# First output step of a unit as seven half-width products instead of a plain product

## The diff under test

O step 0 of every unit moves from the plain steps to the seven-product steps. Its T sums use the first of the two buffers (`sums_buffer(0)` is `t_even`), so each first-half step that follows it uses the other buffer than before. The rounding of its T sums and their second pair are put into P step 2 (m == PLAIN), in ScalarE's and VectorE's queues. GpSimd's queue follows from the table of plain steps and has no line in the diff.

```diff
-    PLAIN_O = (0, 3, 7, 8, 10, 12, 14)
+    PLAIN_O = (3, 7, 8, 10, 12, 14)
     SUMMED_O = tuple(n for n in range(BOTH) if n not in PLAIN_O)
...
@@ ScalarE, both_subs, for m in range(PLAIN, PAIRS)
                     if nxt and m == VT_STEP:
                         hi_of_vt(t, 2)
                         hi_of_vt(t, 3)
+                    if m == PLAIN:
+                        hi_of_t(t, 0, w)
                     tanh_of(t, m, A_, w, nxt)
                     tanh_of(t, m, B_, w, nxt)
                     if not is_plain(t, m - 1):
...
@@ VectorE, both_subs, for m in range(PLAIN, PAIRS)
                     add_to_c(p_steps, p_summed, n, w, True)
+                    if m == PLAIN:
+                        second_t_of(t, 0, w)
                     if not is_plain(t, m - 1):
                         second_t_of(t, m - 1, w)
                     for i in BANK_ORDER:
                         g_of(t, m, i, w)
```

## The computation

```python
# q, k, v: (2, 6016, 256); x below has 12032 rows
attn = v @ softmax(normalised(k).T @ normalised(q) / tau)     # (2, 6016, 256)
x    = (sigmoid(x @ w_gate) * (x @ w_val)) @ w_out            # first MLP,  d_ff 1536
h    = x @ w2_in                                              # second MLP, d_ff 2048
g    = h - tanh(h)
out  = g @ w2_out                                             # (12032, 256)
```

## Baseline

| what | value |
|---|---|
| time, median of 3 | 2184.08 us (2183.9 to 2186.11) |
| the profiled execution's own time | 2185.36 us |
| its span in the profile | 2183.3 us |
| TensorE matmul busy (PE) | 2161.8 us, 99% of the span |
| VectorE (DVE) | 1521.9 us, 70% |
| ScalarE (ACT) | 1304.1 us, 60% |
| GpSimd (POOL) | 1449.6 us, 66% |
| TensorE granted clock | 0.999 |
| one subtraction of g from the up bank, L1812, VectorE | 0.68 us |
| one tanh of a block, L1327, ScalarE | 0.60 us |
| splitting of x2 sums, first starts of units 1 and 12 (L1789) | 217.4 and 2105.7 us, so 171.7 us a unit |

### Profiler output for the unedited kernel

How to read it: one execution, slowest core, us unless ns; L and a number is a source line. 1 busy time by engine, 2 the same in 40 slices (tenths; PEclk the granted TensorE clock), 3 DMA queues, 4 the chain that set the end, 5 groups by cost and what they waited for, 6 DMA issues and landing times. The chain is left out here.

```text
span 2183.3 us, 30634 instructions
## 1 busy us (share of the span) xinstructions
PE 2161.8 (99%) x10663; PEld 1849.3 (85%) x10663; DVE 1521.9 (70%) x2175; ACT 1304.1 (60%) x2088; POOL 1449.6 (66%) x1037
## 2 busy tenths in 40 slices
PE   9998999999999999999999999999999999999999
PEld 7887788888888888888998888888888888888998
DVE  6868776686686677677677577577667568568566
ACT  5655664665665675575575575476466466466554
POOL 1679875776676677577577577477577477667644
PEclk9999999999999999999999999999999999999999
DMA  9879767477467566567667557657647746746656
GB/s 332 296 251 325 274 239 226 159 262 216 158 228 228 180 238 216 193 224 262 197 229 257 194 189 244 190 180 259 191 155 254 204 147 230 236 142 229 236 160 188
DMA packets 328393, 481.09 MB, mean 220 GB/s; under 512 B 202544, under 2 KB 257584, under 8 KB 328240
## 3 DMA queue, kind: packets, MB, share of 16 engines
q1 hardware_dynamic: 319312, 443.52, 61.3%
q0 software_dynamic: 6352, 33.82, 4.1%
q10 hardware_dynamic: 2576, 1.80, 0.3%
HBM read 426.64 MB, written 52.43 MB: 219 GB/s over the span
## 5 line engine op out<-in xcount | busy, mean ns | idle before, releaser
L2040 PE MATMUL up<-vt_hi,ring 128*128 128x512 f32 (+1 forms) x1848 | 561.7, 385 | 0.0
L924 POOL TENSOR_TENSOR g_lo<-func_out,g_hi 128x512 fp32r<-128x512 f32 (+1 forms) x253 | 314.5, 1268 | 360.2 <-ACT g_hi L1252 358.3
L1723 DVE TENSOR_TENSOR held<-up,held 128x512 f32<-128x512 f32 (+1 forms) x204 | 138.2, 677 | 386.4 <-PE up L2040 385.9
L2040 PEld LDWEIGHTS up<-vt_hi,ring 128*128 128x128 f32 x1848 | 347.1, 188 | 62.7
L2040 PE MATMUL up<-x_hi,ring 128*128 128x512 f32 (+1 forms) x1296 | 396.5, 387 | 0.0
L2040 PE MATMUL acc<-g,ring 128*128 128x256 f32 (+3 forms) x1995 | 394.5, 337 | 1.9 <-POOL g L955 1.9
L2040 PE MATMUL up<-vt_lo,ring 128*128 128x512 f32 (+1 forms) x924 | 358.4, 388 | 0.7 <-DVE up L1737 0.5
L2040 PEld LDWEIGHTS acc<-g,ring 128*128 128x128 f32 x1995 | 321.3, 190 | 38.1 <-issue 3.0
L1252 ACT ACTIVATE g_hi<-func_out 128x512 fp32r<-128x512 f32 (+1 forms) x264 | 162.8, 623 | 226.1 <-DVE func_out L1760 187.5
L2040 PEld LDWEIGHTS up<-x_hi,ring 128*128 128x128 f32 x1296 | 244.4, 189 | 43.3
L2040 PE MATMUL up<-x_lo,ring 128*128 128x512 f32 (+1 forms) x648 | 251.7, 388 | 3.0 <-DVE func_out L1812 2.4
(11 more groups left out here) (300 smaller groups left out, 4187.0 us busy)
## 6 DMA issues: line engine op xcount, KB each, us to landing
ring<-w_sums SPq DMA_DIRECT2D x175, 896.0 KB, 6.0
ring<-u_records SPq DMA_DIRECT2D x132, 896.0 KB, 6.5
d_ring<-d_records SPq DMA_DIRECT2D x70, 512.0 KB, 6.0
ring<-w_sums SPq DMA_DIRECT2D x89, 384.0 KB, 3.6
ring<-w_plain SPq DMA_DIRECT2D x24, 512.0 KB, 4.4
ring<-o_lower SPq DMA_DIRECT2D x89, 128.0 KB, 3.8
qk_in<-in_q SPq DMA_DIRECT2D x29, 384.0 KB, 4.0
u_records<-g POOLq DMA_DIRECT2D x12, 896.0 KB, 11.3
```

The source lines that it names most:

```text
L924: pool.tensor_tensor(g1_lo[:, i, tail(w)], func_out[:, i, 0:w], g1_hi[:, i, tail(w)].bitcast(F32), ALU.subtract).then_inc(g_lo_made, 2 if ...
L1723: dve.tensor_tensor(u2, up[B_][:, cut], held[:, HELD_A, cut], ALU.add).then_inc(summed, 1)
L2040: mm = pe.matmul(psum, a, b, start=start and n == 0, stop=stop and n == 2, skip_group_check=shared_bank)
```

## Timing with the edit

The edit cost 4.1% of the run time.

| | before | after |
|---|---|---|
| time, median of 4 | 2183.99 us (2183.51 to 2186.11) | 2274.10 us (2273.00 to 2275.23) |
| ratio, 95% interval | | 1.0411 (1.0393 to 1.0429) |
| the profiled execution's own time, span | 2185.36 us, 2183.3 us | 2275.23 us, 2273.4 us |
| distance of two units (L1789 before, L1791 after) | 171.7 us | (2188.0 - 216.0) / 11 = 179.3 us |

A forecast was written before the change was run, and what follows sets the result against it. The prediction took TensorE, busy 99% of the span, to bound the kernel. A net 5.2 us a unit gave 62 us over 12 units, plus 2 us for the first unit: 2184 + 62 + 2 = 2248 us, range 2232 to 2260.

The forecast's parts named there:

- The saving on TensorE: O step 0 of each unit: 21 matmuls of 256 columns replace 12 of 512, saving 0.22 us a unit, 2.6 us in all.
- The first wait: O step 0: TensorE is ready at about 937.4 and waits some 3.5 us for POOL's lo, done at 940.86.
- The second wait: Next P step: VectorE's subtractions of g free the up banks late, so M1 starts at 943.7 not 939.07, 4.7 us late.
- The extra 2.4 us for a further GpSimd split in the first unit: First unit only: a further POOL split of 2.4 us between steps 0 and 1, counted as 2 us in the sum.
- The further loss behind M1: M5 and M7 lose a few tenths of a us more, as ScalarE does step 1's hi before the last two tanh.
- the forecast's sum of the two waits: Per unit: the chain of waits for lo and for up banks, put at 5.2 us net, 62 us over 12 units.
- The milder miss: VectorE is not held by step 1, leaving only the 3.5 us wait for lo: about 2224 us; no separate chance given.
- The way out that the forecast named: Side engines idle enough that step 0's sums are ready before TensorE asks; only 0.22 us a unit saved: 2181.5 us.

## Afterwards

### Why the prediction had the right direction and too small a size

The measured outcome is 90.1 us slower, and its main cause is that the T sums of the first output step come late, so that TensorE now waits twice in every unit: 36.3 us in total for GpSimd's lo of these sums, and 24.8 us for up banks that VectorE's subtractions of g set free late behind them, where before there were 0 and 2.4 us. With only GpSimd's order changed so that VectorE is no longer held by the next step's first pair, the kernel took 2240.7 us instead of 2274.1 us; with the sums placed in gaps of both engines, the same products and the same side work, it took 2213.1 us.

- The saving on TensorE (0.22 us a unit from 21 narrow matmuls for 12 wide ones): too small to be seen under the rest, and not tested by itself.
- The first wait (3.5 us a unit, because VectorE can make the second pair only behind the sums of the up product): held. It is 3.23 us in unit 5 and 36.3 us in all twelve, and in unit 5 GpSimd's lo started within 0.01 us of the forecast time, counted from the start of the unit.
- The second wait (VectorE can subtract g and free the up banks only after step 1's second pair, and that only after GpSimd's first pair): the mechanism held, the size did not. This is the step that failed. The forecast gave VectorE's second pair 0.85 us and so had the next P step's M1 4.7 us late. In unit 5 of the changed kernel the pair took 2.02 + 0.42 us and M1 came 6.2 us late, because GpSimd's split of the next step's singles (the parts of g used without a sum) runs beside its first subtraction and VectorE is held until the split is over. With that split moved to a time when VectorE has no such subtraction, the kernel took 2253.8 us, so this alone is 20.3 us of the 90. The clue stood in the trace before, where the same subtraction has two durations (count: shortest/median/longest in ns):

```profile
L1833 DVE TENSOR_TENSOR t_even<-func_out,t_even x35: 381/415/2027, 236.0 to 2138.7; 128x256 f32<-128x256 f32 x30, 128x224 f32<-128x224 f32 x5
...
L1833 DVE TENSOR_TENSOR t_even<-g_kept,t_even x22: 424/2488/2519, 287.9 to 2025.4; 128x256 f32<-128x256 f32 x20, 128x224 f32<-128x224 f32 x2
```

  From func_out, in the first half of a unit, its median was 0.42 us, with GpSimd idle beside the one in unit 5; even there one took 2.03 us. From g_kept, in the second half, its median was 2.49 us. The forecast took the duration from the one place and moved it to a time with a neighbour.
- The forecast put the clock at nothing: its sum takes every matmul at full clock. After the first wait the granted clock falls to 0.50 for some us in each unit. With the waits filled by repeated matmuls the clock stayed at 1.00 and the kernel took 2266.7 us, so it costs about 7 us. It is that small because the second wait hides most of the slow matmuls.
- The extra 2.4 us for a further GpSimd split in the first unit did not show. From the first unit's start to the second's it is 188.6 us against 182.2 us before, so the first unit lost 6.5 us, less than the 7.6 us of the average unit. So 2 of the 64 us forecast were for a cost that did not appear.
- The further loss behind M1, "a few tenths" in the forecast, is about 1.4 us a unit in the changed kernel (the units are 7.6 us further apart, and M1 is 6.2 us late in unit 5) and was not taken apart by an experiment.
- With both left-out terms taken away the kernel took 2249.3 us, against 2248 us forecast. In unit 5 its M1 came 4.7 us late, as forecast. So the forecast's sum of the two waits stood, and the 26 us by which it fell short of 2274.1 us are these two terms, to within the few us in which they overlap (20.3 + 7.4 = 27.7, together 24.8). That the totals agree to 1 us is in part luck, as one term of the sum was not there.
- The milder miss that the forecast named, only the first wait left, at about 2224 us: the kernel with GpSimd's order changed is that case, and took 2240.7 us. The 2224 us leave out the half clock too, and there no second wait hides it.
- The way out that the forecast named, side engines idle enough to have the sums ready, was not taken by this change, and it was not reached by hand either: the best placement tried left 28.8 us.

The Trainium skill states both mechanisms. Its page "SBUF — State Buffer", section "Who interferes with whom", says that a VectorE instruction with two SBUF inputs contends with a GpSimd instruction that reads SBUF, since its second input comes through a read interface that they share. The traces agree: the subtraction has two SBUF inputs, and takes 2.02 us beside the split and 0.42 us without it, while the additions of up and held, one input of which is in PSUM, take at most 0.70 us in every one of their instances, also beside a split of 2.41 us. Its page "TensorE: Matmul & The Clock Gate", section "What's actually happening", says that the gate's ratio is set by how busy the array has been recently. The trace agrees, with 1.00 before the wait, 0.50 after it, and 1.000 as the mean when the wait was filled.

### What to carry to other kernels

A step moved to seven products brings a chain over three other engines, and the first step after a change of phase has no earlier step to hide it behind; before counting columns saved, lay that chain beside TensorE's order and ask when its last link comes. A duration is good for a new place only if the neighbour engine does there what it did in the old one: look at the same line's longest and shortest before taking its median. And where a queue in program order was held by another engine's next step, moving one or two instructions of that other engine forward gave back 20 and 33 us here, with no work removed.

### What the runs showed of the hardware beyond what was expected

- A VectorE subtraction of two SBUF tensors is not slowed in proportion but held to about the end of GpSimd's instruction: started at 970.47 beside a split that began at 970.39 and took 1.82 us, it ended at 972.49; started at 948.80 half a us into a 2.38 us split, it ended at 950.95, 0.28 us after it. Started while GpSimd is idle it takes 0.42 us.
- What the half clock costs depends on what stands behind it. With both waits in place it was worth about 7 us, measured by filling the waits. With the second wait removed it lay under matmuls with nothing to hide it (0.50 from 956 to 959 us in unit 5), and that kernel took 2240.7 us; from its four executions, 2234.1 us at a mean clock of 0.992 to 2243.4 us at 0.986, about 2223 us at full clock is estimated, so some 18 us. That kernel was not run with its wait filled.
